# Half as many weight columns for the low part of g in the down projection

## The edit

For each chunk but the last of a pass, `g_lo` is multiplied by the high 64 columns of `w_rest` alone, into the lower 64 partitions of `rest_ps`; the product of `g_lo` with the low rest weights is left out there. The last chunk keeps 128 columns. The order within a pair of chunks is new: first `w_rest` x `g_hi` of both chunks, then for each chunk `w_lo` x `g_hi`, `w_hi` x `g_lo`, the narrow rest product, and `w_hi` x `g_hi`. `both` now takes the PSUM slices themselves.

```diff
             def both(banks, left, right, start=False, stop=False):
 
-                nc.tensor.matmul(banks[0][:, :], left[0], right[0], start=start, stop=stop)
-                return nc.tensor.matmul(banks[1][:, :], left[1], right[1], start=start, stop=stop)
+                for bank, w, v in zip(banks, left, right, strict=True):
+                    done = nc.tensor.matmul(bank, w, v, start=start, stop=stop)
+                return done
...
             def down(m, p, n, e, first=False):
 
 
-                for c in (2 * p, 2 * p + 1):
-                    w_hi, w_rest, w_lo = (halves(wout[m][:, c, k * P:(k + 1) * P]) for k in range(3))
-                    hi, lo = halves(g_hi[:, c % RING, :]), halves(g_lo[:, c % RING, :])
-                    begin, end = c == 0, c == CHUNKS - 1
+                begin, last_pair = p == 0 and not (isinstance(e, int) and e == 0), p == PAIRS - 1
+
+                def rest_by_hi(c):
                     if first and c % QC == 0:
                         pe.wait_ge(wout_lo_ready, 2 * (c // QC) + 2)
                     pe.wait_ge(g_hi_ready, n + c - 2 * p + 1)
-                    if begin and not (isinstance(e, int) and e == 0):
+                    if begin and c == 0:
                         pe.wait_ge(rest_emptied, e)
-                    both(rest_ps, w_rest, hi, start=begin)
+                    both([bank[:, :] for bank in rest_ps], halves(wout[m][:, c, P:2 * P]), halves(g_hi[:, c % RING, :]), start=c == 0)
+
+                def rest_by_lo(c, stop):
+
+                    rows, cols = (slice(0, P), slice(P, 2 * P)) if stop else (LOW, slice(P, D))
+                    return both([bank[rows, :] for bank in rest_ps], halves(wout[m][:, c, cols]),
+                                halves(g_lo[:, c % RING, :]), stop=stop)
+
+                def main_and_rest(c):
+                    end = c == CHUNKS - 1
+                    w_hi, w_lo = halves(wout[m][:, c, 0:P]), halves(wout[m][:, c, 2 * P:3 * P])
+                    hi, lo = halves(g_hi[:, c % RING, :]), halves(g_lo[:, c % RING, :])
+                    if begin and c == 0:
+                        pe.wait_ge(sums_emptied, e)
+                    both([bank[:, :] for bank in y_ps], w_lo, hi, start=c == 0)
                     pe.wait_ge(g_lo_ready, n + c - 2 * p + 1)
-                    done = both(rest_ps, w_rest, lo, stop=end)
+                    both([bank[:, :] for bank in y_ps], w_hi, lo)
+                    done = rest_by_lo(c, end)
                     if end:
                         done.then_inc(rest_done, 1)
-                    if begin and not (isinstance(e, int) and e == 0):
-                        pe.wait_ge(sums_emptied, e)
-                    both(y_ps, w_lo, hi, start=begin)
-                    both(y_ps, w_hi, lo)
-                    both(y_ps, w_hi, hi, stop=end).then_inc(down_done, 1)
+                    both([bank[:, :] for bank in y_ps], w_hi, hi, stop=end).then_inc(down_done, 1)
+
+                rest_by_hi(2 * p)
+                rest_by_hi(2 * p + 1)
+                main_and_rest(2 * p)
+                main_and_rest(2 * p + 1)
```

More of the change, by code:

```diff
@@ L264, in product @@
                 c = 2 * p % RING
-                return both(h_ps[c:c + 2], halves((win_hi, win_lo)[w][m][:, p, unit, :]),
+                return both([bank[:, :] for bank in h_ps[c:c + 2]], halves((win_hi, win_lo)[w][m][:, p, unit, :]),
                             halves(inp[buffer(m, tile, last)][:, v, unit, :]), start, stop)
@@ L326, in zero_products @@
                 for _ in range(count):
-                    both(y_ps, halves(zeros[:, 0:P]), halves(zeros[:, :]), start=True, stop=True)
+                    both([bank[:, :] for bank in y_ps], halves(zeros[:, 0:P]), halves(zeros[:, :]), start=True, stop=True)
             def down(m, p, n, e, first=False):
-                for c in (2 * p, 2 * p + 1):
-                    w_hi, w_rest, w_lo = (halves(wout[m][:, c, k * P:(k + 1) * P]) for k in range(3))
-                    hi, lo = halves(g_hi[:, c % RING, :]), halves(g_lo[:, c % RING, :])
-                    begin, end = c == 0, c == CHUNKS - 1
+                begin, last_pair = p == 0 and not (isinstance(e, int) and e == 0), p == PAIRS - 1
+                def rest_by_hi(c):
                     if first and c % QC == 0:
```

## The computation

```
x   = causal convolution of x over 7 taps     # 4 x 4096 tokens, 192 wide
h   = x @ w_in;  g = max(h, 0) ** 2           # 192 -> 2048
x   = g @ w_out                               # 2048 -> 192
h   = x @ w_in2; g = max(0.01 * h, h)
out = g @ w_out2
```

## Baseline

| | |
|---|---|
| median of 3 runs | 2227.31 us |
| the profiled execution | 2225.8 us, span 2223.7 us |
| PE (matmul) | 2214.1 us, 100% of the span, 19486 instructions |
| PEld (weight load) | 1831.6 us, 82% |
| DVE | 1801.5 us, 81% |
| ACT | 1452.0 us, 65% |
| granted TensorE clock | 1.0 of full speed, mean |

### One profiled run, no edit

One profiled execution on the slowest core, in us unless ns is written; L12 is line 12 of the kernel. 1 busy time (PEld: TensorE's weight loads), 2 busy tenths in 40 slices (PEclk: granted clock), 3 DMA queues, 4 the chain that ended last, 5 costly groups with the idle time before them and its releaser, 6 DMA issues.

```text
span 2223.7 us, 52806 instructions
## 1 busy us (share of the span) xinstructions
PE 2214.1 (100%) x19486; PEld 1831.6 (82%) x19486; DVE 1801.5 (81%) x2923; ACT 1452.0 (65%) x2565; POOL 1.7 (0%) x9
## 2 busy tenths in 40 slices
PE   9999999999999999999999999999999999999999
PEld 8888888888888888888888888888888888888887
DVE  8977888778887788887888877888778887788876
ACT  7766666666666666666666666666666666666665
POOL 0000000000000000000000000000000000000000
PEclk9999999999999999999999999999999999999999
DMA  3101101011010110101100011001010010110100
GB/s 124 49 25 33 31 17 28 24 33 33 14 28 24 33 33 17 26 24 33 33 17 26 24 33 33 17 26 29 28 33 22 25 28 24 33 33 14 28 17 25
DMA packets 37157, 65.39 MB, mean 29 GB/s; under 512 B 4496, under 2 KB 8464, under 8 KB 37136
## 3 DMA queue, kind: packets, MB, share of 16 engines
q1 hardware_dynamic: 36848, 64.83, 10.5%
q10 hardware_dynamic: 288, 0.28, 0.0%
HBM read 19.21 MB, written 12.58 MB: 14 GB/s over the span
## 4 chain that ended last, share of the span: by engine, by line
PE 99%; DVE 0%; ACT 0%; DMA 0%; issue 0%; ACTq 0%
PE h_ps L255 46%; PE y_ps L255 31%; PE rest_ps L255 21%; PE h_ps L256 1%; PE y_ps L256 1%; PE rest_ps L256 0%; DVE conv L654 0%; DMA tap_raw<-taps 0%; ACT act L404 0%; ACT tap_exp L475 0%; ACT rest_low L452 0%; ACT inp L488 0%; DVE rest_both L707 0%; DVE y_rest L721 0%; ACTq L57 0%
## 5 line engine op out<-in xcount | busy, mean ns | idle before, releaser
L255 PE MATMUL h_ps<-inp,win_hi 64*128 64x512 f32 x3072 | 1022.3, 386 | 1.3 <-ACT act L404 1.0
L256 PE MATMUL h_ps<-inp,win_hi 64*128 64x512 f32 x3072 | 1022.3, 386 | 0.0
L412 ACT ACTIVATE g_hi<-g 128x512 fp32r<-128x512 f32 x1024 | 635.9, 633 | 331.9 <-DVE g L693 184.8
L255 PE MATMUL y_ps<-g_hi,wout 64*128 64x512 f32 x2048 | 790.6, 386 | 0.0
L256 PE MATMUL y_ps<-g_hi,wout 64*128 64x512 f32 x2048 | 790.6, 386 | 0.0
L404 ACT ACTIVATE act<-h_ps 128x512 f32<-128x512 f32 x1024 | 555.0, 594 | 352.3 <-PE h_ps L256 348.6
L698 DVE TENSOR_TENSOR g_lo<-g,g_hi 128x512 fp32r<-128x512 f32 x1024 | 686.5, 690 | 107.1 <-ACT g_hi L412 64.8
L255 PEld LDWEIGHTS h_ps<-inp,win_hi 64*128 64x128 f32 x3072 | 565.0, 184 | 120.8 <-issue 2.1
L256 PE MATMUL h_ps<-inp,win_lo 64*128 64x512 f32 x1536 | 592.6, 386 | 0.0
L255 PE MATMUL h_ps<-inp,win_lo 64*128 64x512 f32 x1536 | 592.6, 386 | 0.0
L256 PEld LDWEIGHTS h_ps<-inp,win_hi 64*128 64x128 f32 x3072 | 565.0, 184 | 0.4
(11 more groups left out here) (64 smaller groups left out, 2250.8 us busy)
## 6 DMA issues: line engine op xcount, KB each, us to landing
inp<-inp SPq DMA_DIRECT2D x126, 256.0 KB, 3.7
x_raw<-x_tiles SPq DMA_DIRECT2D x32, 259.0 KB, 3.2
out_tiles<-y SPq DMA_DIRECT2D x32, 256.0 KB, 2.0
out_tiles<-y_rest SPq DMA_DIRECT2D x32, 128.0 KB, 2.3
x_raw_rest<-x_rest SPq DMA_DIRECT2D x31, 131.0 KB, 3.1
stage_in<-w_in_a SPq DMA_DIRECT2D x4, 384.0 KB, 3.9
stage_out<-w_out_a SPq DMA_DIRECT2D x4, 384.0 KB, 4.3
stage_in<-w_in_b SPq DMA_DIRECT2D x4, 384.0 KB, 3.8
```

The costliest lines, as they stand in the source:

```text
L255: nc.tensor.matmul(banks[0][:, :], left[0], right[0], start=start, stop=stop)
L256: return nc.tensor.matmul(banks[1][:, :], left[1], right[1], start=start, stop=stop)
L412: nc.scalar.activation(g_hi[:, c % RING, :], g[:, c % RING, :], ACT.Copy).then_inc(g_hi_ready, 1)
```

## Measured

New time over old: 1.0093, so slower.

The kernel after the change takes 2247.48 us (median of 4 runs, 2246.27 to 2247.79) against 2227.37 us before (4 runs): 20.1 us more, ratio 1.0093, 95% interval 1.0081 to 1.0105. The profiled execution took 2246.27 us, with a span of 2244.5 us.

The account below looks back on a forecast made before the run. The prediction took TensorE to bound the kernel from end to end. Added to the kernel before (2227.37 us), 1,920 switches x 0.105 us = 202 us, with nearly nothing saved by shorter loads, gave 2,430 us, range 2,205 to 2,600 us.

Parts of the forecast that it names:

- the new order would bring no wait: In each pair of chunks: second g_hi asked for about a microsecond earlier, g_lo later; no wait expected from it.
- the delay that the prediction feared: At narrow products among wide ones: weight load not started ahead, as in the opening; 0.09 to 0.10 us for one switch.
- switch of width: At each narrow pair, two switches between 128 and 64 columns if columns count like rows: 1,920 x 0.105 us = 202 us.
- the seam of rows: In the opening, 128-row products give way to 64-row ones; next pair came 0.33 us later instead of 0.24.
- A rising clock: In the opening, at the change from 128 to 64 rows: possibly part of the 0.09 to 0.10 us; no own size.
- The shorter load: At 960 narrow pairs: hidden load saves nearly nothing; rival: columns cost nothing, pair slightly shorter, 2,217 us; chance of faster 0.20.

## Review

### Why the direction was right and the size ten times too large

**What the change does to the time.** The kernel became 20.1 us slower (2227.37 to 2247.48 us, 0.9%) because TensorE meets weights of 64 columns between weights of 128. The order of the products has no part in it that can be seen: the new order with 128 columns everywhere took 2228.1 us against 2227.0 us, ratio 1.0006 (0.9996 to 1.0015), and the narrow product put into the old order took 2246.4 us, ratio 1.0088 (1.0072 to 1.0105). In the trace after, the pair behind each of the 960 narrow pairs of matmuls starts 9.2 ns late, and the next three distances are longer by 1.7, 5.8 and 4.2 ns; then pairs come at 226.7 ns again. With 0.8 ns less ahead of the narrow pair that is 20.0 ns, and 960 times that is 19.2 us.

**What the prediction had right.** It said that TensorE alone sets the time, that the new order would bring no wait, that a narrow product is no cheaper than a wide one, and that a change of width would cost time. Each has its number. PE waits four times in the whole execution, 4.2 us against 4.1 us before. In a kernel that gave five products in a row 64 columns, the second to fourth came 226.7 ns apart, as wide ones do. And that kernel, with 2,496 narrow pairs in 512 stretches, lay 18.0 us over the kernel before, less than the 20.1 us of 960 lone ones: what is paid for is the coming and going of a stretch and not the narrow products. That the direction came out is in part luck, though: the delay that the prediction feared, a load of weights that is not started ahead, does not occur.

**The step that failed.** The prediction priced a switch of width at 0.105 us and took 1,920 of them, for 202 us (0.105 is a little more than the 0.09 to 0.10 us that it had read). Measured, it is 20.1 us / 1,920 = 10.5 ns on average, a tenth. The price came from one place in the opening, where matmuls over 128 rows give way to matmuls over 64 rows. That seam is of another kind: there the load of the new weights had not been started ahead of time; it began together with its own matmul, 0.76 us after the load before it had ended. For a switch of columns the timeline of weight loads after the change shows the load ahead as ever:

```profile
1002.61 0.19 PEld L256 LDWEIGHTS y_ps<-g_lo,wout 64*128 64x128 f32 x2
1002.83 0.14 PEld L256 LDWEIGHTS rest_ps<-g_lo,wout 64*64 64x64 f32 x2
1003.06 0.43 PEld L256 LDWEIGHTS y_ps<-g_hi,wout 64*128 64x128 f32 x4
```

The narrow load starts at 1002.83 us, with the matmul ahead of its own (its own starts at 1003.06 us), and the wide load behind it starts at 1003.06 us in turn. At the seam of rows the load came only with its own matmul. The Trainium skill (TensorEngine Tiling (Array Packing), section Tiling Modes) says that a change of tiling mode drains TensorE; for 128 to 64 rows the seam agrees, for 128 to 64 columns this trace shows no such gap, and what it has instead is 9 ns behind the narrow pair. Whether 64 columns between 128 count as a change of tiling mode at all, no run shows.

Most of the seam's 0.1 us is also there where a load is late without any change of shape. Shortly behind the seam, in the kernel before, PE had waited for its input; the load of `win_hi` began only 0.03 us ahead of its matmul, and the next pair came 0.31 us later instead of 0.227:

```profile
10.43 0.18 PEld L255 LDWEIGHTS h_ps<-inp,win_hi 64*128 64x128 f32 x1 [0.62 <-issue]
...
10.46 0.47 PE L255 MATMUL h_ps<-inp,win_hi 64*128 64x512 f32 x1 [0.22 <-ACT inp L488]
...
10.77 0.39 PE L255 MATMUL h_ps<-inp,win_hi 64*128 64x512 f32 x1
```

A rising clock, which the prediction allowed for, has no part in the seam: the granted clock was 1.00 there in the kernel before, and in the traces of all eight kernels the next pair came 0.33 to 0.34 us later. The prediction had no row on a switch of columns and should have kept the seam as an upper bound, not as the likeliest price.

**The shorter load.** A load of 64 columns took 131 ns against 184 ns; with 96 columns it took 158 ns and with 32 columns 104 ns, 26 to 27 ns for 32 columns. The Trainium skill (TensorE: Matmul & The Clock Gate, section LDWEIGHTS) gives a load 1 / 1.2 ns for a column, 27 ns for 32, and the steps agree with that. The whole load does not: 128 columns would take 107 ns by that rule and took 184 ns. None of the saving reaches the end, since a load runs beneath the matmul before it, and pairs follow each other 226.7 ns apart.

**The rivals.** A fixed price for each narrow pair would have put the kernel with five narrow products in a row at 2274 us; it took 2244.7 us. A price that follows the missing columns falls as well: kernels with 96 and 32 columns in place of 64 lay 27.3 and 23.9 us over the kernel before, and 64 columns 20.1 us. A round of the timeline shows it more sharply: a single narrow pair costs 20.0 ns with 64 columns and with 32, and 53.3 ns with 96. My own first version after the result, one price for each switch, falls too: when the two narrow pairs of a pair of chunks stood together, a stretch cost 33.3 ns and not the 20.0 ns of a lone one. With five in a row 8.4 ns of the 33.3 ns show from the pair before the stretch to its fourth narrow pair and 24.9 ns from the fifth on. That entering and leaving overlap in a lone narrow pair fits these numbers, but it isn't shown by itself.

**What stays open.** Why a change of width moves the pairs is not settled. The width of the load, the width of the matmul and the number of PSUM partitions that it writes changed together in every run, so none is shown to be the one that counts. That the lateness comes up to four pairs behind the change, and that a pair of 96 columns costs most, have no explanation here.

### What to carry to other kernels

Where TensorE is already full and its loads lie beneath the matmuls, fewer weight columns save nothing: with 512 moving columns (those of g or of the input) each, narrow and wide pairs both came 226.7 ns apart here. If some products must do with fewer columns, keep the width even, or put the narrow ones in long runs: a lone narrow pair of 64 columns among wide ones cost 20.0 ns, and two, four or five in a row 33.3 ns together. No kernel with narrow products came out faster than the one before. A price taken from one seam of the trace is worth only as much as the likeness of that seam: see whether the load ahead of it was started early, as it will be in the new place.

### What the runs showed of the hardware

A stream of matmuls that is otherwise even, 226.7 ns with a spread of about half a ns, is put out of step for about four pairs, nearly 1 us, by one pair of another width. A lone pair of 64 columns leaves the same pattern of distances wherever it stands (+9.2, +1.7, +5.8, +4.2 ns), whichever products stand around it, and so does a lone pair of 32 columns. A lone pair of 96 columns, the width nearest to full, costs more: 53.3 ns.

These prices come in steps. Longer than before the change by 20.0, 33.3, 40.0, 46.7 or 53.3 ns, the rounds of the six kernels with narrow products lie 3, 5, 6, 7 and 8 times 6.67 ns above the even round, and the even distance of 226.67 ns is 34 times 6.67 ns. That is read from the start times of these traces; what has this step is not shown.
